# A 15-product bilinear scheme for the second layer's gate and value matmuls, in place of 18 products

### What does this kernel compute?

```python
for t in range(S):
    cur = np.einsum('bhd,bhe->bhde', u[None] * kt, vt)
    y[:, :, t] = np.einsum('bhd,bhde->bhe', rt, state + cur)
    state = w[None, :, :, None] * state + np.einsum('bhd,bhe->bhde', kt, vt)
...
xn = x / rms * rms_g                      # first layer
g = xn @ w_gate
x = (g * sigmoid(g) * (xn @ w_val)) @ w_out
...
gate = 1.0 / (1.0 + np.exp(-(x @ w_gate)))   # second layer
val = x @ w_val
return (gate * val) @ w_out
```

### Which lines change?

The 18 products of three slices and three blocks of 128 input columns, for two halves of tokens, are a 3x3 by 3x2 block product. The change computes it by a bilinear scheme with 15 products: sums of weight blocks (WEIGHTS_OF, made and split on GpSimd and ScalarE during the first layer and stored in DRAM) times sums of input blocks (made on GpSimd once for each 768 tokens). A "run" is such a product set for the gate or the value of three slices, with tiles of 128x384; 2 runs are a pair, 4 pairs cover the 12 slices, and 4 groups of 768 tokens ("super-blocks") cover the tokens, so there are 32 runs. Products that go into several outputs are carried from bank to bank: ScalarE (and once VectorE) copies a bank into SBUF, VectorE adds the copy into another bank, and later products accumulate on top. The down products of the pair before stand behind products 4, 9 and 14 of each run, nine matmuls each; they no longer gather 12 slices in PSUM: ScalarE evicts each group of three slices and GpSimd adds it to a sum in SBUF. The parts of the next super-block's input are cast and split in the last run of a super-block, which frees their places. The first layer's matmuls are as before; its output has one staging buffer instead of two.

```diff
--- before
+++ after
+J2 = 384
+SB2 = 2 * J2
+NSB = B * S // SB2
+CB2 = SB2 // P
+RANK = 15
+TRIPLES = NF // 3
+PAIRS2 = NSB * TRIPLES
+RUNS = 2 * PAIRS2
+PART = 3
...
+WEIGHTS_OF = ((0, 0, 1, 0, 0, 0, 0, 0, 0),
+              (0, 1, -1, 0, -1, 0, 0, -1, 0),
+              (0, 0, 0, 0, 1, 0, 0, 0, 0),
+              (1, 0, 0, 0, 0, 0, 0, 0, 0),
+              (0, 0, 0, 0, 1, 0, 0, 1, 0),
+              (0, 0, -1, 0, 1, 0, 0, 0, 0),
+              (1, 0, 0, 0, 1, 0, 0, 1, 0),
+              (0, 0, 0, 0, 1, 0, 0, 0, 1),
+              (1, 1, 0, 0, -1, 0, 0, 0, 0),
+              (0, 0, 0, 0, 1, 0, 1, 1, 0),
+              (0, 0, -1, -1, 0, 1, 0, 0, 0),
+              (0, 0, 0, 1, 0, -1, 0, 0, -1),
+              (-1, 0, 0, 1, 0, -1, 1, 0, -1),
+              (0, 0, 0, 1, 0, 0, 0, 0, 0),
+              (0, 0, 0, 0, 0, 1, 0, 0, 1))
...
+        up = (ps_t, ps_g, ps_y, ps_x, acc[0], ps_v)
+        rows_bank = (acc[1], acc[2])
...
+        x_parts = arena[:, 0:RANK * SB2].rearrange("p (n h t) -> p n h t", n=RANK, h=2)
+        w_ring = arena[:, RANK * SB2:RANK * SB2 + WSLOTS * PART * 2 * P].rearrange("p (g n h c) -> p g n h c", g=WSLOTS, n=PART, h=2)
+        w_rows = arena[:, 8 * SLICE:].rearrange("p (f h n) -> p f h n", f=NF, h=2)
+        h_parts = xh[:, :].rearrange("p (a i j h t) -> p a i j h t", a=2, i=3, j=2, h=2)
...
+                total(0, x[:, 2, :], x[:, 4, :], ALU.add)
+                total(3, x[:, 1, :], x[:, 3, :], ALU.subtract)
+                total(5, s[0], x[:, 5, :], ALU.subtract, 1)
+                total(2, s[2], x[:, 3, :], ALU.subtract, 3)
+                total(6, x[:, 0, :], s[1], ALU.subtract, 2)
+                total(4, s[4], x[:, 2, :], ALU.subtract, 5)
+                total(7, x[:, 5, :], x[:, 4, :], ALU.subtract)
+                total(9, x[:, 1, :], x[:, 0, :], ALU.subtract)
+                total(11, x[:, 0, :], x[:, 5, :], ALU.add)
+                total(13, x[:, 1, :], x[:, 5, :], ALU.add)
+                total(14, x[:, 0, :], x[:, 4, :], ALU.add)
...
+            def input_part_lo(b, n):
...
+                pool.wait_ge(xp_hi, RANK * b + n + 1)
+                pool.tensor_tensor(x_parts[:, n, 1, :], input_of(n), x_parts[:, n, 0, :].bitcast(f32),
+                                   ALU.subtract).then_inc(xp_lo_pool, 1)
...
+            for p in range(PAIRS2 + 1):
+                ends = p % TRIPLES == TRIPLES - 1
+                b = p // TRIPLES + 1
+                add_rows(p - 1, 0)
+                add_rows(p - 1, 1)
+                add_rows(p - 1, 2)
...
+                if p % TRIPLES == 1 and b < NSB:
+                    input_sums(b)
+                if ends:
+                    input_part_lo(b, 1)
+                hidden_lo2(p, 1)
+                add_rows(p - 1, 3)
+                if ends:
+                    input_part_lo(b, 3)
+                hidden_lo2(p, 0)
+                if ends:
+                    input_part_lo(b, 5)
+                add_rows(p - 1, 4)
+                if ends:
+                    input_part_lo(b, 7)
+                hidden_lo2(p, 3)
+                if ends:
+                    input_part_lo(b, 9)
+                hidden_lo2(p, 2)
+                add_rows(p - 1, 5)
+                if ends:
+                    input_part_lo(b, 11)
+                hidden_lo2(p, 4)
+                hidden_lo2(p, 5)
+                if ends:
+                    input_part_lo(b, 13)
...
+            def copy_up(T, c, u, product, sums, free):
+                act.wait_ge(products, RANK * T + product)
+                if sums:
+                    act.wait_ge(summed, 10 * T + sums)
+                if 10 * T + free > 0:
+                    act.wait_ge(summed, 10 * T + free)
+                act.copy(copies[(10 * T + c) % 4], up[u][:, 0:J2]).then_inc(copied_act, 1)
...
+                copy_up(T, 1, 2, 3, 0, -2)
+                copy_up(T, 2, 1, 4, 0, -1)
+                copy_up(T, 3, 5, 5, 0, 0)
+                copy_up(T, 4, 3, 6, 2, 1)
+                copy_up(T, 5, 2, 8, 0, 2)
+                copy_up(T, 6, 4, 7, 4, 3)
+                copy_up(T, 7, 3, 11, 2, 4)
+                gate_out(p, 1, 9, 5)
+                gate_out(p, 0, 2, 7)
+                evict(p - 1, 0)
+                copy_up(T, 8, 2, 12, 8, 5)
+                evict(p - 1, 1)
+                copy_up(T, 9, 4, 13, 9, 6)
+                gate_out(p, 3, 14, 2)
+                gate_out(p, 2, 15, 8)
+                gate_out(p, 4, 13, 9)
+                gate_out(p, 5, 10, 10)
+                evict(p - 1, 2)
+                T = 2 * p + 1
...
+                copy_up(T, 7, 3, 11, 2, 4)
+                if ends:
+                    input_part_hi(b, 6)
+                hidden_hi2(p, 1)
+                evict(p - 1, 3)
+                if ends:
+                    input_part_hi(b, 7)
+                hidden_hi2(p, 0)
+                if ends:
+                    input_part_hi(b, 8)
+                copy_up(T, 8, 2, 12, 8, 5)
...
+            for p in range(PAIRS2):
+                T, ends, b = 2 * p, p % TRIPLES == TRIPLES - 1, p // TRIPLES + 1
+                copy_first(T)
+                add_up(T, 0, 0, ALU.add, 2, 0)
+                add_up(T, 1, 3, ALU.subtract, 6, 0)
+                add_up(T, 2, 4, ALU.add, 7, 0)
+                add_up(T, 3, 4, ALU.subtract, 7, 3)
+                add_up(T, 4, 1, ALU.add, 9, 0)
+                add_up(T, 5, 5, ALU.add, 10, 0)
+                add_up(T, 6, 0, ALU.add, 2, 1)
+                add_up(T, 7, 2, ALU.add, 12, 0)
+                add_up(T, 8, 4, ALU.subtract, 13, 4)
+                add_up(T, 9, 5, ALU.add, 10, 6)
...
+            def product(T, n, bank, first):
+                b, g = super_of(T), NPARTS * T + n // PART
+                if n % PART == 0:
+                    pe.wait_ge(w_part_in[g % WSLOTS], 16 * (g // WSLOTS + 1))
+                if T % (2 * TRIPLES) == 0:
...
+                w_n = [w_ring[:, g % WSLOTS, n % PART, e, :] for e in range(2)]
+                x_n = [x_parts[:, n, e, :] for e in range(2)]
+                pe.matmul(bank[:, 0:J2], w_n[0], x_n[0], start=first, stop=False, skip_group_check=True)
+                pe.matmul(bank[:, 0:J2], w_n[0], x_n[1], start=False, stop=False, skip_group_check=True)
+                pe.matmul(bank[:, 0:J2], w_n[1], x_n[0], start=False, stop=True, skip_group_check=True).then_inc(products, 1)
...
+            def down_rows(q, c):
+                pe.wait_ge(hlo2_done, 6 * q + (5 if c < 3 else 6))
...
+                if CB2 * q + c >= 2:
+                    pe.wait_ge(evicted, CB2 * q + c - 1)
+                place, t0 = rows_bank[c % 2][:, 0:DM], P * (c % 3)
+                for i in range(3):
+                    h_n = [h_part(q, 2 * i + c // 3, e)[:, t0:t0 + P] for e in range(2)]
+                    w_n = [w_rows[:, 3 * (q % TRIPLES) + i, e, :] for e in range(2)]
+                    pe.matmul(place, h_n[0], w_n[0], start=(i == 0), stop=False)
+                    pe.matmul(place, h_n[0], w_n[1], start=False, stop=False)
+                    last = pe.matmul(place, h_n[1], w_n[0], start=False, stop=(i == 2))
+                last.then_inc(rows_done, 1)
...
+            for T in range(RUNS):
+                q, c = T // 2 - 1, 3 * (T % 2)
+                product(T, 0, freed(T, 3), True)
+                product(T, 1, freed(T, 0), True)
+                product(T, 2, freed(T, 2), True)
+                product(T, 3, freed(T, 1), True)
+                product(T, 4, freed(T, 5), True)
+                down_rows(q, c)
+                pe.wait_ge(copied_dve, T + 1)
+                product(T, 5, up[3], False)
+                product(T, 6, freed(T, 4), True)
+                pe.wait_ge(copied_act, 9 * T + 1)
+                product(T, 7, up[2], False)
+                pe.wait_ge(copied_act, 9 * T + 2)
+                product(T, 8, up[1], False)
+                pe.wait_ge(copied_act, 9 * T + 3)
+                product(T, 9, up[5], False)
+                down_rows(q, c + 1)
+                pe.wait_ge(copied_act, 9 * T + 4)
+                pe.wait_ge(summed, 10 * T + 2)
+                product(T, 10, up[3], False)
+                pe.wait_ge(copied_act, 9 * T + 5)
+                product(T, 11, up[2], False)
+                pe.wait_ge(copied_act, 9 * T + 6)
+                pe.wait_ge(summed, 10 * T + 4)
+                product(T, 12, up[4], False)
+                pe.wait_ge(copied_act, 9 * T + 7)
+                product(T, 13, up[3], False)
+                pe.wait_ge(copied_act, 9 * T + 8)
+                pe.wait_ge(summed, 10 * T + 8)
+                product(T, 14, up[2], False)
+                down_rows(q, c + 2)
+            for c in range(CB2):
+                down_rows(PAIRS2 - 1, c)
 
```

More of the change, by code:

```diff
@@ L125, in fused_attention_ffn @@
         xlo_done = sem("xlo_done")
[L126 to L129, removed]
+        y1_stored = sem("y1_stored")
+        prep_in = sem("prep_in")
+        prep_sums = sem("prep_sums")
+        prep_step = sem("prep_step")
```

(192 more changed lines are left out.)

437 lines of the change are left out of this document (328 added, 109 removed).

### Where does the old version spend its time?

How to read it: one execution, slowest core, us unless ns; L and a number is a source line. 1 busy time by engine, 2 the same in 40 slices (tenths; PEclk the granted TensorE clock), 3 DMA queues, 4 the chain that set the end, 5 groups by cost and what they waited for, 6 DMA issues and landing times.

```text
span 1090.1 us, 14852 instructions
## 1 busy us (share of the span) xinstructions
PE 1070.6 (98%) x5866; PEld 954.2 (88%) x5866; DVE 443.5 (41%) x843; ACT 330.3 (30%) x762; POOL 215.3 (20%) x192
## 2 busy tenths in 40 slices
PE   8989999999999999999999999999999999999997
PEld 7888999999888888888888888888888888888886
DVE  5687455664655545555433322222222222222221
ACT  3344333333332333233333332222222222221222
POOL 5364221232222223212103531000000010010000
PEclk9999999999999999999999999999999999999999
DMA  7341210220211212030014340010010100000000
GB/s 165 94 131 45 59 22 13 55 45 1 66 23 22 51 25 42 1 73 1 1 30 138 96 144 1 1 58 1 1 58 2 58 1 1 29 1 1 29 1 31
DMA packets 106874, 43.99 MB, mean 40 GB/s; under 512 B 76849, under 2 KB 102962, under 8 KB 106802
## 3 DMA queue, kind: packets, MB, share of 16 engines
q1 hardware_dynamic: 106802, 43.01, 15.2%
HBM read 33.56 MB, written 9.44 MB: 39 GB/s over the span
## 4 chain that ended last, share of the span: by engine, by line
PE 78%; issue 13%; POOL 6%; DVE 1%; ACT 0%; DMA 0%; POOLq 0%; SPq 0%; DVEq 0%; ACTq 0%
PE acc L1010 20%; PE ps_g L954 16%; PE ps_v L954 16%; PE ps_x L954 7%; PE ps_t L954 7%; PE ps_y L1010 3%; PE ps_t L912 2%; PE ps_y L934 2%; POOL w_lo L455 1%; PE ps_y L937 1%; POOL bonus L440 1%; POOL k_dec L429 1%; POOL r_dec L428 1%; POOL bonus L438 1%; PE ps_y L930 1%
## 5 line engine op out<-in xcount | busy, mean ns | idle before, releaser
L555 ACT CAST h_hi<-hid 128x512 fp32r<-128x512 f32 (+2 forms) x156 | 91.7, 588 | 299.5 <-DVE hid L754 298.1
L759 DVE TENSOR_TENSOR h_lo<-hid,h_hi 128x512 fp32r<-128x512 f32 (+2 forms) x156 | 116.6, 748 | 66.3 <-ACT h_hi L555 65.9
L754 DVE TENSOR_TENSOR hid<-ps_v,hid 128x512 f32<-128x512 f32 (+2 forms) x120 | 76.0, 634 | 165.0 <-PE ps_v L954 164.3
L954 PE MATMUL ps_g<-x_hi,w_hi 128*128 128x512 f32 (+2 forms) x360 | 138.1, 384 | 0.1
L954 PE MATMUL ps_v<-x_hi,w_hi 128*128 128x512 f32 (+2 forms) x360 | 138.2, 384 | 0.0
L954 PE MATMUL ps_g<-x_hi,w_lo 128*128 128x512 f32 (+2 forms) x360 | 133.5, 371 | 0.0
L954 PE MATMUL ps_g<-x_lo,w_hi 128*128 128x512 f32 (+2 forms) x360 | 133.3, 370 | 0.0
L954 PE MATMUL ps_v<-x_hi,w_lo 128*128 128x512 f32 (+2 forms) x360 | 132.8, 369 | 0.0
L954 PE MATMUL ps_v<-x_lo,w_hi 128*128 128x512 f32 (+2 forms) x360 | 132.6, 368 | 0.0
L549 ACT ACTIVATE hid<-ps_g 128x512 f32<-128x512 f32 (+2 forms) x120 | 66.9, 558 | 145.7 <-PE ps_g L954 145.7
L521 ACT COPY kT<-ps_t 64x128 f32<-64x128 f32 x182 | 47.3, 260 | 165.2 <-PE ps_t L907 164.1
(11 more groups left out here) (136 smaller groups left out, 2028.2 us busy)
## 6 DMA issues: line engine op xcount, KB each, us to landing
raw<-in_r SPq DMA_DIRECT2D x24, 192.0 KB, 3.0
raw<-in_k SPq DMA_DIRECT2D x24, 192.0 KB, 3.5
raw<-in_v SPq DMA_DIRECT2D x24, 192.0 KB, 3.7
y_stage<-y SPq DMA_DIRECT2D x6, 768.0 KB, 6.3
stage<-in_moe_w_gate SPq DMA_DIRECT2D x20, 192.0 KB, 2.7
stage<-in_moe_w_val SPq DMA_DIRECT2D x20, 192.0 KB, 2.8
stage<-in_moe_w_out SPq DMA_DIRECT2D x20, 192.0 KB, 3.3
out<-raw SPq DMA_DIRECT2D x5, 768.0 KB, 4.0
```

Of the source, the lines that this page charges most:

```text
L555: act.copy(h_hi[:, n % 2, 0:tokens(n)], hid[:, n % 2, 0:tokens(n)]).then_inc(hhi_done, 1)
L754: dve.tensor_tensor(hid[:, n % 2, 0:tokens(n)], src[:, 0:tokens(n)], hid[:, n % 2, 0:tokens(n)], ALU.mult).then_inc(hid_done, 1)
L759: dve.tensor_tensor(h_lo[:, n % 2, 0:tokens(n)], hid[:, n % 2, 0:tokens(n)], h_hi[:, n % 2, 0:tokens(n)].bitcast(f32), ALU.subtract).then_ ...
L954: last = pe.matmul(out_ap, lhs, rhs, start=(done == 0), stop=(done == total - 1))
```

### How long did it take before?

| | before |
|---|---|
| median of three runs | 1093.65 us |
| the profiled execution, its own time | 1091.98 us |
| its span | 1090.1 us |
| PE busy, matmuls | 1070.6 us (98%), 5866 |
| DVE (VectorE) busy | 443.5 us (41%), 843 instructions |
| ACT (ScalarE) busy | 330.3 us (30%), 762 instructions |
| POOL (GpSimd) busy | 215.3 us (20%), 192 instructions |
| mean granted TensorE clock | 0.997 of full speed |
| share of the chain that ended last | PE 78%, issue 13%, POOL 6% |

### What happened to the run time?

Run time went up by 3.7%.

The change makes the kernel slower: 1132.59 us (median of four runs, 1130.96 to 1134.15) against 1092.58 us before in the same comparison, a ratio of 1.0366 (95% interval 1.0346 to 1.0387), 40.0 us more.

The account below looks back on a forecast made before the run. TensorE was taken to bound the second layer: 45 us saved against 68 us of losses, a little allowed for overlap, made it slower by about 20 us, 1113 us, range 1075 to 1138.

Parts of the forecast that it names:

- the 45 us: Second layer, TensorE: 2304 matmuls at 0.175 us take 403 us instead of 448, 45 us less if TensorE never waits.
- that TensorE would wait: Second layer: copies, sums and splits inside a run of 12.6 us make TensorE wait; losses together 68 us.
- copy 8: ScalarE's copy that product 14 needs, behind two sigmoids or casts and an eviction: about 0.7 us late each run, 22 us.
- the regular pairs: GpSimd finishes a pair's last low parts after the next down group is due: about 0.6 us in 16 pairs, 10 us.
- The failed step: Change of super-block: added ScalarE casts and GpSimd splits delay the first down group about 9 us, three times, 27 us.
- the start, the bubble and the tail: Start without down groups, bubble between the layers, and tail with a last addition and unhidden down groups: 9 us.
- A little for overlap: Small allowance for overlap, taken when 68 us of losses against 45 us saved became slower by about 20 us.

### Why the forecast of a slower kernel held, and where it was off

**The main cause.** The bilinear scheme does save TensorE 45 us (448 us of matmuls become 2304 x 0.175 = 403), and the matmuls of the changed layer then wait or run at half clock (0.32 us from start to start) for 80 us; the layer also starts 6 us later. About half of that lies in the order of GpSimd's instructions: the low parts of the hidden tile (the remainders that its splits make), for which the next down products wait, stand in its queue behind additions and splits that nobody needs yet. With only that order changed, the same instructions took 1093.35 us in place of 1132.59, about 0.1% from the kernel before (ratio 1.0011, interval 1.0001 to 1.0021).

**Right: the 45 us, and that TensorE would wait.** Matmuls of 384 columns start 0.17 to 0.18 us apart after the change too, and a run with no wait, seen when the third group of down matmuls was put before product 14, the last of a run, took 12.61 us against the 12.6 us forecast.

**Right in size, wrong in worth: copy 8.** Product 14 waits for ScalarE's copy of a bank (copy 8), which stands behind sigmoids, casts and an eviction in ScalarE's queue. The wait was put at 0.7 us a run, 22 us in all; it is 0.70 to 0.76 us in a regular run, 27.3 us in all with the changes of super-block. But it isn't 27 us that an earlier copy gives back. With copy 8 ahead of a sigmoid and an eviction (or an eviction and a cast) the wait fell to 0.39 us and the kernel took 1143.52 us, longer by 11; on top of the new GpSimd order it took 1101.97 us, longer by 8.6. With the nine matmuls of a down group put over it the wait was gone and the time was 1133.28 us, as after. Each time what was gained at product 14 turned up as a wait of down matmuls for low parts or evictions, as half clock behind such waits or, at the change of super-block, as a wait for a VectorE split whose cast had moved back.

**Right about the engine, wrong about the sizes: the regular pairs.** GpSimd's last low parts of a pair were to be 0.6 us late in 16 pairs, 10 us. Away from the changes of super-block they are 1.88 us late in seven pairs, 13 us: only where additions of evicted rows stand between the low parts. In pairs without additions, among them the one that has the eleven input sums, nothing waits. Moving two additions of each pair behind the low parts gave 24.2 us, more than the 13, because those at the changes of super-block and in the last pair moved too.

**The failed step: the change of super-block.** The forecast took the input parts for 768 columns, 0.9 us for a cast and 1.9 us for a split; they have 384, and take 0.52 us and 1.0 to 1.33 us. With the forecast's own sum these sizes would give well under its 9 us a change. Yet the first change costs 10.7 us (two runs of 14.96 and 22.45 us against 13.37 and 13.33) and the other two 11.4 and 10.2: that the size came out near was luck. The first 10.7 us are 5.8 us of wait for GpSimd, 2.2 us of matmuls that start 0.32 us apart and not 0.175, 1.2 us more at product 14 than in a regular run, and 1.2 us behind VectorE. Two things that the forecast didn't have make up most of it. GpSimd begins late: it stood idle for 5.37 us before the first low part while two splits behind it in the queue could have run, and only then did 14 instructions in a row. And the granted clock is 0.56 of full speed from 756 to 761 us, right behind the wait. With two splits put ahead of the first low part and two behind the last, and nothing else changed, the wait for GpSimd at a change fell to 2.0 us and the kernel took 1117.75 us. The Trainium skill says, in "PSUM — Partial Sum Buffer", section "Engine vs sequencer instructions", that the queues of ScalarE, VectorE and GpSimd are strictly first in, first out; the idle 5.37 us agree.

**Missing: half clock and the end of layer one.** The forecast had 9 us for the start, the bubble and the tail, and nothing for the clock. The slow matmuls of layer two cost 12.2 us. In the last block of layer one, eleven input sums in one piece on GpSimd hold up the split of the down weights, and through ScalarE and VectorE TensorE for 4.28 us, with some 2.9 us of slow matmuls behind (read from the trace; no run changed it). These terms, and the 5 us by which copy 8 was put too low, are most of what lies between the 20 us forecast and the 40 us measured. "A little for overlap" was deducted, and should not have been.

**What stays open.** With GpSimd's order mended, 43 us of waits are left in the changed layer and eat nearly the whole saving, 27 of them at copy 8. That an earlier copy does not shorten a pair of runs then (26.66 us as against 26.70) suggests a second chain, through evictions and low parts, that is about as long; this is not shown. Which order of ScalarE's and VectorE's queues would shorten both was not tried, nor was the third down group before product 14 together with the new order on GpSimd.

### What carries over to other kernels?

A scheme that trades matmuls for sums and copies has its gain in the matmul engine and its bill in the queues of the others: before sizing it, write down for each in-order queue what stands ahead of the instruction that the matmuls wait for, and put additions and preparation that nobody needs yet behind it. A wait seen at one instruction is only worth its length if the next one in the loop has slack: here a wait of 0.7 us in nearly every one of 32 runs gave nothing back when it was shortened. A long wait can be paid twice: at the changes of super-block the 5.7 to 5.9 us of wait came with half clock, which cost up to 2.8 us more.

### What was not expected of the hardware?

The stages of the kernel after, by window: length, busy time and instructions of each engine, the granted clock as a share of 2.4 GHz, DMA share, GB/s.

```profile
655.00:661.00 6.00, 4.43 (x25) 3.79 (x23) 5.13 (x12) 3.81 (x9) 2.00 (x2) 1.00 1.00 391
661.00:665.00 4.00, 4.00 (x14) 4.00 (x15) 2.80 (x6) 2.52 (x7) 3.46 (x4) 0.57 0.49 152
665.00:675.00 10.00, 9.46 (x55) 9.15 (x54) 4.19 (x9) 5.17 (x13) 9.84 (x11) 1.00 0.54 156
750.00:756.00 6.00, 0.32 (x2) 0.22 (x2) 2.11 (x3) 1.31 (x4) 6.00 (x7) 0.80 0.07 29
756.00:761.00 5.00, 5.00 (x18) 5.00 (x19) 0.78 (x2) 0.33 (x1) 1.66 (x2) 0.56 0.01 2
761.00:765.00 4.00, 4.00 (x25) 4.00 (x24) 2.31 (x5) 1.69 (x5) 0.00 (x0) 1.00 0.64 194
```

After the wait of 5.68 us the granted clock is 0.56 from 756 to 761 us, most of that stretch at 1.2 GHz, and TensorE, never idle in it, starts 17 matmuls in 5 us, most of them 0.32 us apart. The Trainium skill tells of the like in "TensorE: Matmul & The Clock Gate", section "HAM oscillation — how this bites in real kernels": in a kernel whose matmuls wait for DMA between bursts, the wait lets the clock drop and the next burst starts slow. The rows after the long wait agree. What was not expected is the first pair of rows: from 661 to 665 us the clock is 0.57 too, after a stretch in which TensorE was busy 4.43 of 6 us and had no wait above 1.25 us.

VectorE's splits of the next input have two operands in SBUF, and their length depends on GpSimd. Two of them in the kernel after, before GpSimd's burst and in it (timeline of VectorE):

```profile
737.14 0.55 DVE L1181 TENSOR_TENSOR arena<-y_stage,arena 128x384 fp32r<-128x384 f32 x1
...
749.79 1.28 DVE L1181 TENSOR_TENSOR arena<-raw,arena 128x384 fp32r<-128x384 f32 x1 [0.53 <-ACT arena L873]
```

The same shape takes 0.55 us while GpSimd stands idle and 1.28 us beside it; of the 24 such splits from 655 us on, nine ran with GpSimd idle, in 0.55 us each, and twelve wholly beside it, in 0.74 to 1.31 us. The Trainium skill says, in "SBUF — State Buffer", section "Who interferes with whom", that a VectorE instruction with two SBUF inputs contends with a GpSimd instruction that reads SBUF; these rows agree. VectorE's bank sums, with one operand in PSUM, keep 0.55 to 0.57 us, beside GpSimd or not.
